# Attention of a fused kernel rewritten: order of batches, decay exponents, scores, state sums and gate

## What was changed

Tiles now alternate between the batches (tile i is step i // 4 of batch i % 4), with one state buffer for each batch and all loops unrolled. The bias and the cumulated decay of a head become rows of one product with rounded operands: one product for four heads of a parity, contraction over 32 rows, 512 columns; one exponential for four heads. Scores are products on rows 0 to 39 or 64 to 103 only, one for each head, without zero padding; k and q are loaded without the second copy of q. State sums are 40 by 41 tiles on two column blocks. The product with the output gate moves to GpSimd and is written in place into `x`. Logits are formed once for four tiles, the other way round, and turned. The gates are scanned in three phases (128, 256 and 384 steps) on 128 partitions, and the later phases lie between the first tiles. There are four load slots in place of three.

```diff
-    qk = [put(f"qk{i}", [P, 4, PAIRS, T], F32) for i in range(QK_SLOTS)]
+    qk = [put(f"qk{i}", [P, 2, PAIRS, T], F32) for i in range(SLOTS)]
...
+    PHASES = ((0, 1), (1, 3), (3, NC))
+    def place(i):
+
+        return i % B, i // B
...
-                for i in range(H // 2):
-                    last = act.activation(decay[c % 2][:, half, i, :], ps_cum[half][:, i, :], ACT.Exp,
-                                          bias=ccol[:, c, bass.ds(b * H + half * (H // 2) + i, 1)])
-                last.then_inc(sem("exp_ready"), 1)
+                    act.activation(decay[i % 2][:, a, :, :], ps_cum[a], ACT.Exp).then_inc(sem("exp_ready"), 1)
...
-                for i in range(H // 2):
-                    last = pe.matmul(ps_cum[half][:, i, :], sel[:, half * (H // 2) + i, :],
-                                     cumr[:, bass.ds(b, 1), c * T:(c + 1) * T].rearrange("k a t -> k (a t)"), start=True, stop=True)
+                    pe.matmul(ps_cum[a], a_rows[rows, c * T:(c + 1) * T], cum_of[c % 2][rows, a * PAIRS:(a + 1) * PAIRS, :],
+                              start=True, stop=True).then_inc(sem("cum_spread"), 1)
...
-                for i in range(PAIRS // 2):
-                    n = half * (PAIRS // 2) + i
-                    last = pe.matmul(ps_qk[half][:, 2 * i:2 * i + 2, :], qk_now[:, K_ALL, n, :], qk_now[:, Q_EVEN::Q_ODD, n, :],
-                                     start=True, stop=True)
+                for n in range(PAIRS):
+                    for a in range(2):
+                        rows = slice(LOW * a, LOW * a + D)
+                        last = pe.matmul(ps_qk[a][:, n, :], now[rows, 1, n, :], now[rows, 0, n, :], start=True, stop=True)
...
-                for k, (k0, ks) in enumerate(KCH):
-                    last = pe.matmul(ps_logit, xT[0:ks, k, :], phis[0:ks, k, :], start=k == 0, stop=k == NK - 1)
+                for k, (k0, ks) in enumerate(KCH):
+                    for b in range(B):
+                        last = pe.matmul(ps_logit[NSLOT * b:NSLOT * (b + 1), :], phis[0:ks, k, :], xT[0:ks, k, b, :],
+                                         start=k == 0, stop=k == NK - 1)
...
-                    for n in range(PAIRS):
-                        last = pe.matmul(bank[6][0:KW, 2 * n * D1:2 * (n + 1) * D1], nt[slot][:, n * KW:(n + 1) * KW],
-                                         vw[c % 2][:, 2 * n:2 * n + 2, :].rearrange("s a e -> s (a e)"), start=True, stop=True)
+                for n in range(PAIRS):
+                    for a in range(2):
+                        last = pe.matmul(ps_state[LOW * a:LOW * a + D, n, :], nt[i % SLOTS][:, n * KW + LOW * a:n * KW + LOW * a + D],
+                                         vw[i % 2][:, n, a, :], start=True, stop=True)
...
+            for i in range(NG):
+                if i + 2 < NG:
+                    spread(i + 2)
+                if i + 1 < NG:
+                    scores(i + 1)
+                if i >= 6 and i % B == 2:
+                    logits((i - 6) // B)
+                if i >= 7 and i % B == 3:
+                    turn_logits((i - 7) // B)
...
+                across(i)
+                within(i)
+                share(i)
...
+                if i >= 2:
+                    turn_x(i - 2)
...
-                dve.tensor_tensor(ytile[c % 2][:, :, :], scaled_num[:, :, :], sig, ALU.mult).then_inc(sem("y_ready"), 1)
+                pool.tensor_tensor(y, scaled_num[i % 2][:, :, :], y, ALU.mult).then_inc(sem("y_ready"), 1)
...
-                sp.dma_start(x[:, bass.ds(g, 1), :].rearrange("p a n -> p (a n)"),
-                             ytile[c % 2][:, :, :].rearrange("p h d -> p (h d)")).then_inc(sem(f"x_stored{c % 2}"), 16)
```

More of the change, by code:

```diff
@@ L44 @@
 LOW = 64
-QK_SLOTS = 3
+SLOTS = 4
+KINDS = 4
+GATE_SLOTS = 3
 RING = 7
@@ L84, in put @@
         return t
-    Q_EVEN, Q_ALL, K_ALL, Q_ODD = range(4)
-    qk = [put(f"qk{i}", [P, 4, PAIRS, T], F32) for i in range(QK_SLOTS)]
[L89 to L93, removed]
+    qk = [put(f"qk{i}", [P, 2, PAIRS, T], F32) for i in range(SLOTS)]
+    nt = [put(f"nat{i}", [P, NAT], F32) for i in range(SLOTS)]
+    decay = [put(f"decay{i}", [P, 2, PAIRS, T], F32) for i in range(2)]
+    wts = [put(f"wts{i}", [P, 2, PAIRS, T], F32) for i in range(2)]
+    vw = [put(f"vw{i}", [P, PAIRS, 2, D1], F32) for i in range(2)]
     scaled = put("scaled", [P, H, D1], F32)
     numden = put("numden", [P, H, D1], F32)
-    scaled_num = put("scaled_num", [P, H, D], F32)
+    scaled_num = [put(f"scaled_num{i}", [P, H, D], F32) for i in range(2)]
     absden = put("absden", [P, H], F32)
-    state = put("state", [P, PAIRS, 2, D1], F32)
+    state = [put(f"state{b}", [P, PAIRS, 2, D1], F32) for b in range(B)]
     state_dec = put("state_dec", [P, PAIRS, 2, D1], F32)
-    xT = put("xT", [P, NK, P], F32)
+    xT = put("xT", [P, NK, B, P], F32)
+    logT = put("logT", [P, P], F32)
+    lmax4 = put("lmax4", [P, B * NSLOT], F32)
+    m_rows = put("m_rows", [P, S], F32R)
     att_end = cursor[0]
@@ L156, in own_slots @@
         return band[rows, k, :].rearrange("p k (e x) -> p k e x", x=STEP)[:, :, :, 0:SPE]
[L159 to L167, removed]
+    zone_gate = zone_ring + (RING - GATE_SLOTS) * slot_bytes
+    gate = [at(f"gate{i}", [P, S], F32, zone_gate + i * S * 4) for i in range(8)]
+    gf, gi, gm, ga, gcum, gmask, cum_rest, bias_rest = gate
+    cum_hi = at("cum_hi", [P, S], F32R, zone_gate + 8 * S * 4)
+    bias_hi = at("bias_hi", [P, S], F32R, zone_gate + 9 * S * 4)
+    assert 10 * S * 4 <= GATE_SLOTS * slot_bytes
     x = at("x", [P, NG, DM], F32, zone_x)
@@ L210, in load_s_w1, with over_phases, tile_of, qk_landed @@
         return a, b
[L213 to L239, removed]
+    def over_phases(c):
+        return 0 if c < 1 else 1 if c < 3 else 2
+    PHASES = ((0, 1), (1, 3), (3, NC))
+    NCS = NG - B
+    def place(i):
+        return i % B, i // B
+    def tile_of(i):
+        b, c = place(i)
         return b * NC + c
+    def qk_landed(i):
+        return 32 * (i // SLOTS + 1)
+    def nat_landed(i):
+        return 16 * (i // SLOTS + 1)
     with nc.Block(no_gpsimd_drain=True) as block:
@@ L270, in _, with load_o @@
[L270 to L275, removed]
+            for b in range(B):
+                for j, dst in ((0, gf), (1, gi)):
+                    src = gates[j, b * H:(b + 1) * H, :].unsqueeze(0).to_broadcast([KINDS, H, S])
+                    sp.dma_start(dst[32 * b:32 * b + 32, :], src).then_inc(sem("gates_in"), 16)
+            def load_o(phase):
+                lo, hi = PHASES[phase]
+                for b in range(B):
+                    sp.dma_start(x[:, b * NC + lo:b * NC + hi, :], o_nat[b, :, lo:hi, :]).then_inc(sem(f"o_in{phase}"), 16)
@@ L276, in _ @@
+            load_group(0)
+            load_o(0)
+            sp.wait_ge(sem("pads_zero"), SLOTS)
+            for i in range(1, SLOTS):
+                load_group(i)
             n = DM // P
@@ L301, in _ @@
[L301 to L305, removed]
+            load_o(1)
+            for i in range(NG):
+                if i + SLOTS < NG:
+                    sp.wait_ge(sem("sums_ready"), i + 1)
+                    if i < NCS:
+                        sp.wait_ge(sem("share_ready"), i + 1)
+                    load_group(i + SLOTS)
+                if i == 3:
+                    load_o(2)
+                if i < NK * RING:
+                    e, k = i // NK, i % NK
+                    k0, ks = KCH[k]
+                    if e == RING - GATE_SLOTS and k == 0:
+                        sp.wait_ge(sem("rows_split"), 6)
+                        sp.wait_ge(sem("cols_turned"), 2)
+                    sp.dma_start(w1_ring[0:ks, i, :], s_w1[e, k0:k0 + ks, :]).then_inc(sem("s_w1_early"), 16)
@@ L318, in _ @@
-            pool.memset(ones[:, :], 1.0).then_inc(sem("ones_ready"), 1)
[L319 to L330, removed]
@@ L363, in _, with mask @@
-            pool.wait_ge(sem("eal_ready"), 1)
-            over_groups(pool, step)
+            for i in range(1, SLOTS):
+                pool.memset(qk[i][:, 0, :, :], 0.0).then_inc(sem("pads_zero"), 1)
+            pool.memset(ones[:, :], 1.0).then_inc(sem("ones_ready"), 1)
+            for b in range(B):
+                pool.memset(state[b][:, :, :, :], 0.0).then_inc(sem("state_zero"), 1)
+            def mask(i):
+                for a in range(2):
+                    pool.wait_ge(sem("exp_ready"), 2 * i + a + 1)
+                    pool.affine_select(out=decay[i % 2][:, a, :, :], in_=decay[i % 2][:, a, :, :], compare_op=ALU.is_ge,
+                                       fill=0.0, base=0, pattern=[[0, PAIRS], [1, T]], channel_multiplier=-1)\
+                        .then_inc(sem("decay_ready"), 1)
@@ new lines, in fade_state @@
+            def fade_state(i):
+                if not B <= i < NCS:
+                    return
+                b, c = place(i)
+                pool.wait_ge(sem("state_ready"), i)
+                if i == B:
+                    pool.wait_ge(sem("eal_ready"), 1)
```

(175 more changed lines are left out.)

435 lines of the change are left out of this document (190 added, 245 removed).

## The program it belongs to

```python
for t in range(S):
    kt, vt, qt = (k[:, :, t], v[:, :, t], q[:, :, t])
    m_new = np.maximum(f_gate[:, :, t] + m, i_gate[:, :, t])
    f_stab = np.exp(f_gate[:, :, t] + m - m_new)
    i_stab = np.exp(i_gate[:, :, t] - m_new)
    m = m_new
    C = f_stab[:, :, None, None] * C + i_stab[:, :, None, None] * np.einsum('bhd,bhe->bhde', vt, kt)
    n = f_stab[:, :, None] * n + i_stab[:, :, None] * kt
    h_tilde = np.einsum('bhde,bhe->bhd', C, qt)
    denom = np.maximum(np.abs(np.einsum('bhd,bhd->bh', n, qt)[:, :, None]), 1.0)
    o = 1.0 / (1.0 + np.exp(-o_gate[:, :, t]))
    y[:, :, t] = o * h_tilde / denom
...
logits = x @ phi
```

## The kernel as it stood

| | |
|---|---|
| time, median of 3 | 1109.68 us |
| span of the profiled execution | 1104.8 us |
| TensorE products / weight loads, busy in the span | 1048.9 (95%) / 992.9 us (90%) |
| VectorE / ScalarE / GpSimd, busy in the span | 545.0 / 343.3 / 147.8 us |
| DMA | 25169 packets, 79.77 MB |

### Its profile

The page is one execution under the profiler, slowest core; times in us unless marked ns, Lnnn a source line. Parts: engine busy times, 40 slices in busy tenths (PEclk is TensorE's granted clock), DMA queues, the critical chain, the costliest instruction groups (busy, mean ns, idle before and its releaser), DMA issues.

```text
span 1104.8 us, 19509 instructions
## 1 busy us (share of the span) xinstructions
PE 1048.9 (95%) x6996; PEld 992.9 (90%) x6996; DVE 545.0 (49%) x1140; ACT 343.3 (31%) x782; POOL 147.8 (13%) x127
## 2 busy tenths in 40 slices
PE   4889989897979999999999999999999999999998
PEld 3778979883537999999999999999999999999998
DVE  6556464645046544454454454444454445445444
ACT  3372222311112333333333333333333333333332
POOL 6322131311222001100200100020020002000000
PEclk9788786965969999999999999999999999999999
DMA  5775555525992002000200200010020001000111
GB/s 144 219 209 145 143 160 153 157 61 206 387 278 79 1 0 67 1 0 4 65 0 0 67 0 0 12 55 0 0 66 0 0 20 46 0 0 1 53 36 54
DMA packets 25169, 79.77 MB, mean 72 GB/s; under 512 B 4144, under 2 KB 10288, under 8 KB 23088
## 3 DMA queue, kind: packets, MB, share of 16 engines
q1 hardware_dynamic: 25136, 79.33, 23.4%
HBM read 67.06 MB, written 3.93 MB: 64 GB/s over the span
## 4 chain that ended last, share of the span: by engine, by line
PE 71%; DMA 3%; DVE 1%; SPq 1%; issue 0%; ACT 0%; DVEq 0%
PE bank L675 20%; PE bank L673 20%; PE bank L674 20%; PE bank L663 8%; DMA w_more<-in_m_w 3%; PE bank L965 1%; PE bank L1011 1%; PE bank L932 1%; SPq L649 0%; SPq L632 0%; PE bank L1051 0%; SPq L633 0%; DVE acc L781 0%; DVE pcol_part L1160 0%; PE bank L949 0%
## 5 line engine op out<-in xcount | busy, mean ns | idle before, releaser
L674 PE MATMUL bank<-w_lo,h_hi 128*128 128x320 f32 x1536 | 475.6, 310 | 0.0
L675 PE MATMUL bank<-w_hi,h_lo 128*128 128x320 f32 x1536 | 475.1, 309 | 0.0
L673 PE MATMUL bank<-w_hi,h_hi 128*128 128x320 f32 x1536 | 475.1, 309 | 0.0
L687 DVE SCALAR_TENSOR_TENSOR h_lo<-bank,h_hi 128x384 fp32r<-128x384 f32 x512 | 285.0, 557 | 383.5 <-ACT h_hi L682 383.5
L682 ACT ACTIVATE h_hi<-bank 128x384 fp32r<-128x384 f32 x512 | 251.3, 491 | 518.9 <-PE bank L663 518.9
L673 PEld LDWEIGHTS bank<-w_hi,h_hi 128*128 128x128 f32 x1536 | 289.6, 189 | 0.0
L675 PEld LDWEIGHTS bank<-w_hi,h_lo 128*128 128x128 f32 x1536 | 289.1, 188 | 0.0
L674 PEld LDWEIGHTS bank<-w_lo,h_hi 128*128 128x128 f32 x1536 | 289.1, 188 | 0.0
L663 PE MATMUL bank<-cT,a_buf 128*128 (+1 forms) x512 | 173.5, 339 | 1.6 <-DMA a_buf<-a_lo 1.2
L781 DVE SCALAR_TENSOR_TENSOR acc<-bank,prob,acc 128x320 f32 (+1 forms) x192 | 103.8, 541 | 3.0 <-PE bank L675 2.9
L663 PEld LDWEIGHTS bank<-cT,a_buf 128*128 128x128 f32 x512 | 96.4, 188 | 2.0 <-DMA a_buf<-a_lo 1.3
(11 more groups left out here) (149 smaller groups left out, 504.7 us busy)
## 6 DMA issues: line engine op xcount, KB each, us to landing
qk<-in_qk_t SPq DMA_DIRECT2D x48, 240.0 KB
s_w<-in_s_w SPq DMA_DIRECT2D x8, 1280.0 KB, 9.1
raw<-in_m_w SPq DMA_DIRECT2D x8, 1280.0 KB, 5.7
nat<-in_nat SPq DMA_DIRECT2D x24, 372.0 KB, 5.8
w_ring<-in_s_w SPq DMA_DIRECT2D x14, 512.0 KB, 5.9
w_more<-in_m_w SPq DMA_DIRECT2D x5, 1024.0 KB, 18.8
x<-in_o_nat SPq DMA_DIRECT2D x4, 960.0 KB, 9.0
x<-ytile SPq DMA_DIRECT2D x24, 160.0 KB, 2.1
```

What stands on the lines that cost most here:

```text
L673: pe.matmul(dst, h_hi[j % HBUF][:, cols], w2_hi[par][:, j, :], start=j == 0, stop=False)
L674: pe.matmul(dst, h_hi[j % HBUF][:, cols], w2_lo[par][:, j, :], start=False, stop=False)
L675: last = pe.matmul(dst, h_lo[j % HBUF][:, cols], w2_hi[par][:, j, :], start=False, stop=j == FJ - 1)
L687: dve.scalar_tensor_tensor(h_lo[j % HBUF][:, :], bank[6 + j % 2][:, 0:TB], 0.0, h_hi[j % HBUF][:, :].bitcast(F32), ALU.max, ALU.subtract). ...
```

## Timing with the edit

Change in run time: +1.3%.

The kernel takes 1123.96 us after the change (four runs, 1117.18 to 1129.74) and 1107.8 us before (four runs): a ratio of 1.013, 95% interval 1.0085 to 1.018. It got 1.3% slower, clear of the noise, where 1060 us were forecast.

The account below looks back on a forecast made before the run. TensorE was taken to set the pace in attention, until about 257 us. Savings of 41 us in 24 tiles, 10 us of qk wait and 3 us at the start made about 54, shaded to 50: 1060 us, range 1036 to 1085.

Parts of the forecast that it names:

- The step that failed: In attention, per-tile durations from the profile before, less the saving of each rewritten product: 1.7 us per tile together.
- the sum: Attention saves 1.7 us per tile, 41 us in 24 tiles; with other terms about 54 us, shaded to 50.
- The term of the scores: Scores in attention, 3.1 us per tile: about 1 us saved if row blocks overlap, otherwise nothing; 0.6 counted.
- The spreading: Spreading of decay exponents, about 1.25 us per tile: two products of 512 columns put at 0.55 us, 0.7 saved.
- State sums and logits: Per tile in attention: state sums (1.1 us) split into twice as many smaller products, 0 saved; logits (0.57 us), 0.4 saved.
- The wait for q and k: Wait for qk in attention, 15.1 us: largely goes with fewer bytes, a fourth slot and no y stores; 10 us saved.
- The start: First spreading, at 17.60 us: near 12 with a 128-column first scan, but gate work moves into VectorE's first tiles; 3 us net.
- What follows attention: Stages after about 257 us wait for attention and stay untouched, so attention's savings come off the end one for one.
- The strongest way to the other side: Small products run serially with weight loads exposed; scores and state sums cost 3 us more per tile, about 1130 us; slower 0.03.

Follow-up runs that it names:

- the run with the burst: Kernel after the change with 14 products of 128 by 128 on 512 columns on TensorE before attention: 1121.66 us, beside 1113.67 us before the change.

## Review

### Why the prediction was wrong

The kernel was forecast at 1060 us and took 1123.96 us, against 1107.8 us before. The main cause: with the score products on 40 rows, two at a time on separate row blocks, TensorE stays at 1.2 GHz through all of attention, where it had run at 2.4 GHz for more than half of it (a granted clock of 0.77 on the mean). Put alone into the kernel before the change, narrow scores make it 4.8% slower (1163.92 against 1111.06 us). Taken out of the changed kernel, with all else of the change kept but the place of some small tables, they make it 5.9% faster than before the change (1046.36 against 1111.06 us). They aren't enough by themselves: with the spreading of the exponents on 128 rows in place of 32, which also made the decays other numbers, the same narrow scores ran at 2.4 GHz and the kernel took 1024.42 us.

- **The step that failed** is the one that took TensorE's durations as given and subtracted terms: "Scores cost 59.4/19 = 3.1 us ... I count 0.6" saved, and nothing for the products that the change doesn't touch. The trace of before had a warning in it: its granted clock of 0.83 and 0.87 showed an engine that went up and down within the stage, so the durations held only for that mix. From 60 to 240 us the sums within a tile went from 2.0 us per tile (37.6 us in 19 tiles) to 3.5 us (62.6 us in 18 tiles), and those with the state from 1.1 us (18.0 us in 16 tiles) to 2.0 us (35.3 us in 18 tiles). Together that is 2.3 us lost per tile, more than the 1.7 us that the sum had counted as gained in all its terms.
- **The term of the scores** was right in kind and too small: 0.6 us was counted, and they went from 3.1 to 2.0 us per tile (36.6 us in 18 tiles), although the level fell. At the lower level they went from 3.72 to 2.08 us, at the higher from 1.94 to 1.16 us, so the row blocks do overlap. TensorEngine Tiling (Array Packing) of the Trainium skill, section Theoretical Speedup, gives up to 2 times for a contraction of at most 64 rows; the trace shows 1.8 and 1.7 times.
- **The spreading** was put at 0.55 us for two products of 512 columns, from no row, and 0.7 us was counted as saved. It took 1.22 us at the lower level and 0.73 us at the higher, where eight products took 1.94 and 1.09 us. As the level fell, only 0.2 us per tile was left of the gain (24.9 us in 19 tiles before, 20.7 us in 18 tiles after).
- **State sums and logits.** The eight small state sums were counted as no gain. They take 0.78 us at the lower level against 1.66 us for whole ones there, and with whole sums put back attention ended 10.5 us later. The logits, with their turning, went from 1.0 us per tile (18.6 us in 19 tiles) to 0.5 us (8.8 us in 18 tiles), near the 0.4 us forecast as saved.
- **The wait for q and k**, 15.1 us between 60 and 240 us, is gone, as forecast. It is gone at the higher level too: with scores on 128 rows TensorE is busy for 40.00 of 40 us from 60 to 140 us.
- **The start** was forecast near 12 us in place of 17.60 us, and came at 17.86 us. The short first scan saved time, but VectorE waited 10.64 us for the gates, until 12.93 us. Before, they came in two loads and the scan started at 3.32 us; now they come in eight, whose issue alone takes 5.52 us. What the rest of the wait is due to wasn't tested.
- **What follows attention** was taken as untouched. It took 5.3 us more (853.2 against 847.9 us), at a lower granted clock near its start (0.50 against 0.66 in two stretches of 30 us) and with the DMA engines busy; what caused it stays open.
- **The strongest way to the other side** was named as small products with weight loads exposed, 3 us more for scores and state sums, and about 1130 us. Both got cheaper. That 1130 us lies near the measured time is luck: the loss came from products outside of them.
- **That the sum comes near once the level is back is in part luck.** With scores on 128 rows the kernel takes 65 us less than the one before, and 50 us were forecast. But it has nothing of the gain on scores, and it holds 2.4 GHz for nearly all of 60 to 180 us (0.99), which the one before didn't. What the change is worth at one level can be estimated from single tiles that ran at 2.4 GHz: 7.3 us before (from 152.96 to 160.22 us), 6.2 us with scores on 128 rows, and 5.3 us with narrow scores and the spreading on 128 rows. The last two have no logits in them, which add about 0.25 us on the mean. So, as an estimate, about 1.7 us per tile is saved in the last case, as much as the sum said, and 0.8 us without the narrow scores. In 24 tiles that 0.8 us is about 20 of the 65 us; the rest is put down to the level.

TensorE: Matmul & The Clock Gate, section What's actually happening, of the Trainium skill says that the engine starts throttled and activity releases it. This case shows that being recorded busy isn't enough: TensorE is recorded busy for 40.00 of 40 us from 60 to 220 us, and its 16 instructions within a tile take 3.55 us against 1.88 at the higher level. With 14 products of 128 rows put in front of attention the level rose at about 9.6 us, and it fell at 23.3 us, in the first tile.

What stays open: whether it is the 40 rows of the score products or their running two at a time that loses the level, as the two were always changed together. Open too is why every run with scores on 128 rows was fast (1040.01 to 1048.72 us in five runs, with the level held in both traces), but comes late and not surely with a spreading on 128 rows of which 96 are zero (1065.95 to 1110.82 us in four runs), and is up for nearly all of 60 to 163 us where those rows carry numbers but the decays are others (1024.42 us in one run). Zeros alone don't explain it: the scores on 128 rows have zeros in 88 of the 128 rows of k, and hold the level all the same.

### What to carry to other kernels

A product packed into fewer rows of TensorE can be faster by itself and cost the engine its higher level, and then every other product of the stage pays. Before a rewrite, look whether the clock alternates in the stage (a granted clock between 0.5 and 1.0), and after it compare the duration of a product that wasn't touched. Change one shape at a time: here one part of a large change lost about 78 us (1123.96 us with it and 1046.36 us without, in groups of runs where the kernel before took 1107.8 and 1111.06 us), and hid all that the rest had gained.

### What the runs showed of the hardware

- One kernel's attention, at equal instruction counts, took 248.6 us (17.86 to 266.5 us) with the spreading on 32 rows and 153.8 us (17.26 to 171.1 us) on 128 rows with summed exponents, which made the decays other numbers; the same 16 instructions on 41 columns took 3.55 us at 1.2 GHz and 1.92 us at 2.4 GHz.
- The clock shown for a stretch ahead of the first recorded change is 1.00 whatever the level: the same durations stood beside 1.00 after the change and beside 0.50 in the run with the burst.
- Score products on 128 rows, 88 of them zeros in k, were followed by the higher level in each of two traces (a granted clock of 0.96 to 1.00 in the stretches from 60 to 180 us). A spreading on 128 rows, 96 of them zeros, had both levels within one trace (0.50 from 60 to 140 us, 1.00 from 157 to 204 us), and its four runs took 1065.95 to 1110.82 us.
